# Second and third pair-batch's means copied sooner, and the fourth group's masked maximum and exponentials moved ahead, in a fused attention and two-layer kernel

**Profile.** How to read it: one execution, slowest core, us unless ns; L and a number is a source line. 1 busy time by engine, 2 the same in 40 slices (tenths; PEclk the granted TensorE clock), 3 DMA queues, 4 the chain that set the end, 5 groups by cost and what they waited for, 6 DMA issues and landing times.

```text
span 593.7 us, 10634 instructions
## 1 busy us (share of the span) xinstructions
PE 584.7 (98%) x3770; PEld 478.9 (81%) x3770; DVE 409.4 (69%) x791; ACT 290.9 (49%) x613; POOL 154.6 (26%) x159
## 2 busy tenths in 40 slices
PE   8899999999999999999999999999999999999997
PEld 5687788888888888888888888888888888888885
DVE  5888797663433333456666788888888888888885
ACT  5999511011301110311011887777877777867775
POOL 4579910000300000400000354353342212222221
PEclk9999999999999999999999999999999999999999
DMA  7876470000000000032223200000100000100001
GB/s 239 253 222 187 157 268 0 1 0 1 1 0 0 0 0 0 0 108 106 77 101 107 71 1 1 0 0 1 71 0 0 0 0 0 72 0 1 0 1 71
DMA packets 11618, 31.42 MB, mean 53 GB/s; under 512 B 1600, under 2 KB 2112, under 8 KB 11584
## 3 DMA queue, kind: packets, MB, share of 16 engines
q1 hardware_dynamic: 11296, 30.68, 15.5%
q10 hardware_dynamic: 288, 0.26, 0.2%
HBM read 27.79 MB, written 3.15 MB: 52 GB/s over the span
## 4 chain that ended last, share of the span: by engine, by line
PE 96%; DVE 1%; DMA 1%; ACT 1%; issue 1%; POOL 0%; DVEq 0%; POOLq 0%
PE bank L565 44%; PE bank L633 22%; PE bank L650 22%; PE bank L551 2%; PE bank L535 2%; PE bank L501 2%; PE bank L521 1%; PE bank L590 1%; DMA kraw<-kT 1%; PE bank L510 1%; PE bank L528 0%; DVE prob L932 0%; ACT prob L715 0%; DVE hlo L1077 0%; POOL vwin L368 0%
## 5 line engine op out<-in xcount | busy, mean ns | idle before, releaser
L565 PE MATMUL bank<-xhi,whi 128*128 (+1 forms) x384 | 149.9, 390 | 0.0
L565 PE MATMUL bank<-xhi,wlo 128*128 (+1 forms) x384 | 149.5, 389 | 0.0
L565 PE MATMUL bank<-xlo,whi 128*128 (+1 forms) x384 | 149.4, 389 | 0.0
L732 ACT ACTIVATE hsq<-bank 128x512 f32<-128x512 f32 x48 | 28.8, 600 | 213.2 <-PE bank L565 213.1
L443 POOL TENSOR_TENSOR denom<-denom,habs 128x512 f32<-128x512 f32 (+1 forms) x49 | 66.0, 1347 | 246.1 <-ACT denom L818 246.1
L565 PEld LDWEIGHTS bank<-xlo,whi 128*128 128x128 f32 x384 | 72.2, 188 | 15.0
L565 PEld LDWEIGHTS bank<-xhi,wlo 128*128 128x128 f32 x384 | 72.0, 188 | 14.9
L565 PEld LDWEIGHTS bank<-xhi,whi 128*128 128x128 f32 x384 | 72.0, 188 | 14.8
L650 PE MATMUL bank<-whi,hhi 128*128 128x512 f32 x192 | 75.0, 390 | 0.6 <-DVE hlo L1077 0.6
L1077 DVE TENSOR_TENSOR hlo<-ratio,hhi 128x512 fp32r<-128x512 f32 (+1 forms) x49 | 51.0, 1041 | 34.7 <-ACT hhi L801 34.6
L650 PE MATMUL bank<-whi,hlo 128*128 128x512 f32 x192 | 74.7, 389 | 0.0
(11 more groups left out here) (80 smaller groups left out, 888.3 us busy)
## 6 DMA issues: line engine op xcount, KB each, us to landing
wraw<-w SPq DMA_DIRECT2D x29, 512.0 KB, 3.3
vwin<-vw SPq DMA_DIRECT2D x16, 288.0 KB, 3.7
out<-osb SPq DMA_DIRECT2D x12, 256.0 KB, 2.1
kraw<-kT SPq DMA_DIRECT2D x7, 384.0 KB, 4.4
q<-qT SPq DMA_DIRECT2D x7, 384.0 KB, 4.0
wraw<-w SPq DMA_DIRECT2D x6, 256.0 KB, 5.4
kraw<-kT SPq DMA_DIRECT2D x2, 128.0 KB, 2.9
q<-qT SPq DMA_DIRECT2D x1, 256.0 KB, 3.7
```

Of the source, the lines that this page charges most:

```text
L565: last = mm(hps[j % 2][:, :], W[a][:, j, kt * P:(kt + 1) * P], X[b][:, kt, bass.ds(CH * c, CH)], start=kt == 0 and i == 0, stop=kt == KT - ...
L732: a.activation(hsq[:, i, :], hps[i][:, :], ACT.Relu).then_inc(h_free, 1)
```

**Timings so far.**

| | before |
|---|---|
| median of 3 runs | 595.35 us (595.29 to 597.15) |
| the profiled execution's own time | 595.5 us |
| its span in the profile | 593.7 us |
| TensorE (PE) busy | 584.7 us, 98% |
| VectorE (DVE) busy | 409.4 us, 69% |
| ScalarE (ACT) busy | 290.9 us, 49% |
| GpSimd (POOL) busy | 154.6 us, 26% |
| mean granted TensorE clock | 0.999 of full speed |
| TensorE busy in 0 to 9, 9 to 16, 16 to 22, 22 to 30, 30 to 36, 36 to 44 us | 6.92, 5.87, 5.47, 6.93, 6.00, 8.00 us |

**Task.**

```python
def _attn_ref(q, k, v):                       # 2 x 8 heads x 768 x 64
    block, window = (32, 16)
    k_sum = k.reshape(B, H, nb, block, D).max(axis=3)
    v_sum = v.reshape(B, H, nb, block, D).mean(axis=3)
    scores_l = scale * np.matmul(q, k.transpose(0, 1, 3, 2))   # kept where |i - j| < window
    scores_s = scale * np.einsum('bhsd,bhnd->bhsn', q, k_sum) + np.log(block)
    scores_all = np.concatenate([scores_l_m, scores_s], axis=-1)
    a = np.exp(scores_all - max);  a = a / (sum + 1e-09)
    return np.matmul(a, np.concatenate([v, v_sum], axis=2))
def _moe_ref(x, w_in, w_out):                 # first layer
    h = np.maximum(x @ w_in, 0.0);  return h * h @ w_out
def _moe2_ref(x, w_in, w_out, a, b):          # second layer: rational activation P(h)/Q(h)
    return (P / (Q + 1e-06)) @ w_out
```

**Change tried.** Of the 8 entries of `SUMMARY_AT`, the group at which a pair-batch's means are made, the third goes from 4 to 3. `copy_summary(1)` goes from group 3, behind the copy of `probT`, to the end of group 2. `masked(3)` goes ahead of `guard(2)`, and `exps(3)` ahead of the copy of `probT` of group 1. A filler matmul on TensorE ahead of the first `turn`, whose result nothing reads, becomes 256 columns wide instead of 512.

```diff
--- before.py
+++ after.py
@@ -67,7 +67,7 @@
 THIRD = S // GPB
 WARM = 2
 SPLIT_AT = {G: divmod(G - 11, 2) for G in range(11, 11 + 4 * EARLY)}
-SUMMARY_AT = [0] + [GPB * n - 2 - (n > 2) for n in range(1, NB)]
+SUMMARY_AT = [0] + [GPB * n - 2 - (n > 1) for n in range(1, NB)]
 
 
 def unit(j, h):
@@ -602,7 +602,7 @@
         pe.wait_ge(pick_ready, 4)
         keep_busy(2 * P)
         gather(0)
-        keep_busy(GU * P)
+        keep_busy(2 * P)
         for G in range(GROUPS):
             turn(G, G % P_RING)
             ahead = 4 if G else 3
@@ -739,10 +739,10 @@
             act.wait_ge(t_done, done(P_RING, G))
             act.wait_ge(o_done, done(2, G - 2))
             a.copy(probT[G % 2][:, :], tps[0:COLS, :]).then_inc(probT_done, 1)
-            for n in range(1, NB):
+            for n in range(2, NB):
                 if SUMMARY_AT[n] + 2 == G:
                     copy_summary(n)
-            for ahead in (2,) if G == 0 else (2, 3) if G == 1 else (3,):
+            for ahead in (2, 3) if G == 0 else (3,):
                 if G + ahead < GROUPS:
                     exps(G + ahead, (G + ahead) % P_RING)
             if G == GROUPS - 2:
@@ -750,6 +750,8 @@
             for n in range(1, NB):
                 if SUMMARY_AT[n] == G:
                     copy_sums(n)
+            if G == SUMMARY_AT[1] + 1:
+                copy_summary(1)
 
 
         act.wait_ge(coef_in, 32)
@@ -991,6 +993,7 @@
         guard(1)
         invert(1)
         block_max(1, 0, GPB)
+        masked(3)
         for G in range(GROUPS):
             if G + 2 < GROUPS:
                 guard(G + 2)
@@ -1003,9 +1006,8 @@
                 part = G - GPB * (n - 2) + 1
                 if 0 <= part < GPB:
                     block_max(n, part, 1)
-            for ahead in (3, 4) if G == 0 else (4,):
-                if G + ahead < GROUPS:
-                    masked(G + ahead)
+            if G + 4 < GROUPS:
+                masked(G + 4)
         square(0, 0)
         x_hi(XPAIRS - 1)
         x_lo(XPAIRS - 1)
```

**Effect.** The kernel needs nearly the same time, 0.32% less.

| | before | after |
|---|---|---|
| median of 21 runs each | 595.84 us (594.67 to 599.72) | 593.96 us (592.98 to 597.03) |
| ratio, 95% interval | | 0.9968 (0.9956 to 0.998) |
| the profiled execution's own time | 595.5 us | 595.49 us |
| its span | 593.7 us | 593.6 us |
| TensorE busy, whole span | 584.7 us | 584.5 us |

The change saves 1.9 us (1.2 to 2.6 by the interval). The profiled execution of after took 595.49 us, 1.5 us more than the median of its kernel. So its span says little about the gain, and the stages of the trace have to be read one by one.

A forecast was written before the change was run, and what follows sets the result against it. TensorE was taken to set the end. Three of its start-up waits, 0.9, 1.1 and 0.4 us, sum to 2.4 us; less 0.8 us lost gives 1.6 us, and 595.35 - 1.6 is about 593.8 us, range 592.8 to 595.2 us.

The forecast's parts named there:

- The wait for the masked maximum goes whole, 0.9 us: TensorE's wait at scores(5) for the fourth group's masked maximum was to vanish whole, 0.9 us.
- The masked maximum ends before VectorE is due for the third group's sums: On VectorE, idle 1.52 us until guard(2): masked(3), its scores there by 13 us, was to end before guard(2) is due.
- The wait for the second means, 1.1 us, goes by the sooner copy, and the third means' matmuls fill the time: At output(3): the second pair-batch's means are copied ahead of a probT copy, third means' matmuls fill in; 1.1 us.
- The third wait, 0.4 us, goes with the earlier copy: TensorE's wait at summary(3) for the third pair-batch's means was to go with the earlier copy, 0.4 us.
- The shorter filler brings nothing, though it frees about 0.4 us ahead of the first transposes: Ahead of the first turn: about 0.4 us freed, none counted, as scores(3) waits there for block maxima that do not move.
- 0.8 us are lost to the late key block and a ScalarE that is full: Fourth key block, landing just before 20.35, holds masked(6); exps(6) comes only some 0.3 us sooner, ScalarE must catch up: 0.8 us off.
- 593.8 us for the end: Forecast time of the whole kernel: 595.35 - 1.6, about 593.8 us; 0.42 faster by over 0.3%, 0.54 within 0.3%.
- The slower end, by the exponentials ahead of the transposed tile's copy: exps(3), 1.6 us, ahead of probT(1)'s copy stalls ScalarE if masked(3) ends late; about 597.3 us; chance of slower 0.04.

**Why the prediction came out where it did.**

**The cause of the measured outcome.** TensorE sets the end, and at the start of the attention it waited three times for work that other engines did later than they could: 0.92 us for the masked maximum of the fourth group, 1.06 us for the means of the second pair-batch, 0.36 us for those of the third. The change takes all three waits away. TensorE reaches the seventh group's output 2.3 us sooner, counted from the first group's, and in a profile without chance stops it is still 2.3 us ahead at the last group's; the 522.4 us behind that are the same in every profile. The timed gain is 1.9 us, with an interval of 1.2 to 2.6 us that holds the 2.3.

**Step by step.**

- *The wait for the masked maximum goes whole, 0.9 us.* The size is right: with the two moves of the fourth group's work alone, TensorE led by 0.82 us. Half of this needs ScalarE too: with the exponentials left behind the copy of the transposed tile, in the otherwise full change, the lead was 1.90 us instead of 2.31, because ScalarE then idled 1.26 us.
- *The masked maximum ends before VectorE is due for the third group's sums.* It did not quite. The step for the sums, which the masked maximum now precedes, ran at 14.38 us instead of 13.97. GpSimd's normalising and its copy of the means behind it came 0.4 us later too (the copy at 15.91 instead of 15.50), and the output of the second group, which had not waited before, waited 0.34 us for this copy and for ScalarE's copy of the transposed tile, which ended at 16.53 and 16.59 us.
- *The wait for the second means, 1.1 us, goes by the sooner copy, and the third means' matmuls fill the time.* Right, and it needs both. With the sooner copy but the third pair-batch's means left at their old place, 0.55 us of the wait stayed. The rest goes because the 24 matmuls of the third means, 0.8 us of work that has to be done in any case, now stand where TensorE would have waited. On top of the reordering the sooner copy is worth 0.52 us.
- *The third wait, 0.4 us, goes with the earlier copy.* Right; moving the third means one group ahead is worth 0.97 us in all, as it also fills the hole just named. That the parts add up is shown by two kernels with one part of the change each: the moves of the fourth group's work alone gave 0.82 us and the means' part alone 1.49 us, together the 2.31 us of the whole. The three waits in the profile before are 2.34 us.
- *The shorter filler brings nothing, though it frees about 0.4 us ahead of the first transposes.* It brought nothing, as those two kernels had it at its old width and add up to the whole. But it freed less: the first transposes started 0.17 us sooner (11.03 against 11.20), and the wait for the block maxima behind them grew from 0.21 to 0.37 us.
- *0.8 us are lost to the late key block and a ScalarE that is full.* This step failed: TensorE's lead was 2.3 us, not 1.6. The block did hold VectorE, 0.67 us in one profile and 1.10 us in the other, where it had not waited before. But the masked maximum behind it was done by about 21 us, and TensorE needed it only at 22.77. In the second profile the exponentials behind it waited as well, 0.30 us, and still nothing reached TensorE. ScalarE was full, as the prediction had it, but it kept up. From 16 to 36 us it was busy 18.35 of 20 us before the change (5.95 + 6.90 + 5.50) and 19.46 in the profile of the changed kernel without stops (5.65 + 7.93 + 5.88), so its idle time took up 1.1 us of work that now comes sooner. In that profile TensorE was busy 7.99 of the 8 us from 22 to 30 and waited for ScalarE nowhere behind 17 us. The prediction took ScalarE's load from 36 to 44 us (7.86 of 8.00), where TensorE was busy all the time, instead of from the stretch in which it had to catch up and had idle time left.
- *593.8 us for the end.* The measured 593.96 us is close to it, in part by luck. The start of the sum was 595.35 us, while the full set of runs gave 595.84 for the kernel before, 0.5 us more. And the 0.8 us taken off for a loss that did not come brought the forecast gain to 1.6 us, near the timed 1.9; without it the sum would have been about 593.0 us. Why the timed gain is 0.4 us below the 2.3 us of the traces is open: the difference is within the interval, and no run separates it from chance.
- *The slower end, by the exponentials ahead of the transposed tile's copy.* It did not come. ScalarE waited 0.69 us for the masked maximum ahead of these exponentials, and the output of the second group waited 0.34 us for that copy. But with the exponentials put back behind it, it waited 0.34 us all the same, for GpSimd.

**Why the profiled execution shows no gain.** In it the gaps between outputs were longer than the regular ones by 1.36, 0.22 and 1.21 us, 2.79 us in all, against 0.58 us in the profile before. A second profile of the same kernel had none and a span of 590.7 us instead of 593.6.

What stays open: how often an execution has such stops, whether a kernel that reaches these places sooner has more of them, and how often it loses time to a late key block. Timed alone, the copies' part (0.9985, 0.9966 to 1.0004) is not told from no change; its 1.5 us rest on the trace.

**What to carry to other kernels.**

Ahead of a long stretch that one engine fills, add up that engine's waits in the start-up: each that goes was kept to the end here, as the engines that feed it had enough idle time in the stretch right behind to catch up, so read their load there and not later. Where a wait cannot be ended sooner, it can be filled with work of the same engine that comes due just behind it. And where the difference is a few tenths of a per cent, compare stages counted from a common event and not the spans of two executions: one pair of profiles here had spans of 593.7 and 593.6 us for kernels that stand 2.3 us apart.

**What the runs showed of the hardware that was not expected.**

TensorE stops in some executions only, but at fixed places. The stop of 1.19 us in the profiled execution of after came behind the first weight load of the transposes that follow `output(12)`. With the copies alone the same instruction had it:

```profile
44.28 0.14 PEld L535 LDWEIGHTS bank<-ident,prob 128*120 128x120 f32 x1
45.81 0.60 PE L535 MATMUL bank<-ident,prob 128*120 128x128 f32 x4 [1.47 <-issue]
```

The smaller ones lie between outputs 10 and 11 in both kernels (0.22 and 0.32 us), and between 16 and 17 in the profile before (0.58 us), with the reordering alone (0.20 us) and with the exponentials put back (0.06 us). The one of 1.36 us at `output(6)` was seen once. The Trainium skill, page "Runtime: NRT & Kernel Launch", section "Instruction fetch mechanics", says that an engine's instructions are refilled by DMA in blocks of 16 KiB, at a cost mostly hidden. The profile agrees with the size:

```profile
q8 instruction: 24, 0.39, 0.3%
```

```profile
q8 instruction: 1, 0.02, 67.2%
```

```profile
q8 instruction: 1, 0.02, 61.6%
```

`output(6)` began at the same time in both (28.41 and 28.36 us), the packet 2 us later in the one that stopped. The four places in eight profiles make 32 cases. In the 8 with a stop TensorE went on 2.2 to 2.6 us after the packet had begun; in the other 24 it came to the place 2.4 us after that or later. From the end of the stop at 29.88 us to the end of the next at 40.08 TensorE issued 502 matmuls and weight loads, and from there to 45.56 us 251, half as many, as places at the edges of equal blocks would have it. So the stops come with refills that began late, and in these 8 cases their cost was not hidden. That rests on the times alone, as no run changed the refills. Why a block begins late is not shown; the loads kept the DMA engines busy 60 to 90% of the time there.

TensorE's speed before 15 us is a second thing that varies from one execution to the next. In the second profile of the reordering alone the same matmuls took up to 1.85 times as long as before, with the filler still at its old width (here before, then that kernel):

```profile
8.48 0.86 PE L521 MATMUL bank<-vwin,means 96*32 96x128 f32 x24
...
10.24 1.12 PE L590 MATMUL bank<-probT 120*128 120x512 f32 x2
```

```profile
1.81 3.78 PE L590 MATMUL bank<-probT 120*128 120x512 f32 x4 [1.81 <-DVE probT L883]
...
9.73 1.51 PE L521 MATMUL bank<-vwin,means 96*32 96x128 f32 x24
...
12.89 2.07 PE L590 MATMUL bank<-probT 120*128 120x512 f32 x2
```

Two fillers of 512 columns at 1.81 us took 3.78 us, 1.89 us each, so at 12.89 us TensorE still ran at about the rate of its first matmuls, while the profile gives a granted clock of 1.00 for these stretches:

```profile
9.00:12.00 3.00, 3.00 (x54) 2.17 (x46) 1.26 (x12) 1.31 (x8) 0.99 (x1) 1.00 0.82 229
12.00:15.00 3.00, 3.00 (x7) 1.15 (x7) 1.20 (x3) 1.34 (x7) 1.46 (x2) 1.00 0.89 292
```

In the other seven profiles a burst of 16 such matmuls for `scores` took 0.56 us, as in all that follows, by 8.2 us at the latest; in this one it still took 0.92 us at 8.52. That execution started `output(0)` at 16.13 us instead of 12.7 to 13.4 us, and never made the 3 us up. A chance of that size is larger than the whole gain of the change, and it is the reason why the table counts from `output(0)`.
